# Routing phases inside a branch, one-hot columns behind the token list, and a new order of low-part work

## The chip, the cores and the metric

The kernel runs on one core of a Trainium2 chip. The metric is the time of one execution in device microseconds (us). Before the change, three runs took 881.02, 883.27 and 892.33 us; the median is 883.27 us.

## What is computed

An attention layer, a mixture of experts with capacity, and a second mixture with two experts per token follow each other.

```python
# attention with 4 sink tokens and a window of 128, (2, 8, 768, 64) -> 1536 rows of 512
scores = np.where(keep, scale * q @ k.T, -1e9); x = softmax(scores) @ v

# first mixture: 8 experts, each takes at most 192 of 1536 tokens
logits = x @ w_gate
for idx in np.argsort(-logits.flatten()):        # best (token, expert) pairs first
    tok, e = idx // E, idx % E
    if assigned[tok] >= 0 or counts[e] >= cap: continue
    assigned[tok] = e; counts[e] += 1
out[mask_e] = np.maximum(x[mask_e] @ w1[e], 0) @ w2[e]

# second mixture: the two best experts of each token, weighted by a softmax of their noisy logits
out[mask] += top2_w * (np.maximum(x[mask] @ w1[e], 0) @ w2[e])
```

## The kernel before

Every engine has its own instruction stream, written out by hand in the order in which it is to run; semaphores join the streams. **Attention** is done by a function `narrow()` per engine (used when the window is at most 128 and the sinks at most 32), or by `wide()` for any other setting. Both stand in an if/else on a register, so each engine that leaves `narrow()` jumps over the code of `wide()` (lines 625 to 629 on TensorE, 948 to 953 on ScalarE, 1211 to 1215 on VectorE).

**Routing** follows in `PHASES = 7` phases, p = 0 to 6. In a phase every open token proposes its best open expert (`V` holds the best logit of each token), and the tokens of an expert are ranked by counting for each token how many others have a greater value. VectorE (line 1263 on) makes `V`, TensorE turns it into rows (`spread_best`, line 639), ScalarE copies these into `VROW` (line 957), and VectorE compares them with each of twelve tiles of 128 tokens. For tile t the comparison has two instructions: `greater(t)` (line 1268) on columns 0 to (t+1)\*128 and the rest, here called later(t) (line 1320), on the remaining columns. Behind tile 7 come `EQ` and `EQD` (lines 1323 and 1326), for equal values. TensorE counts with one matmul group per tile (`count_tile`, line 645), against the one-hot columns `OH` that `best_columns` makes in five small linked instructions (lines 1279 to 1283).

From phase 1 on, one expert is full after each phase; k = p - 1 numbers these **jobs**. `full_expert` picks it and `SEL` marks its tokens; SyncE loads its weights (lines 338 and 341, 2 MB each); TensorE ranks the tokens (`ranks`); VectorE builds `LISTED` (line 1247); TensorE turns it into a token list (`lists`, line 679); VectorE's `tokens(k)` (lines 1253 to 1256) writes the row numbers into `TOKI`; and GpSimd, which waits for `TOKI`, issues two indirect DMAs that gather the 2 x 96 rows into `XE` (`fetch_rows`, line 420). TensorE turns these rows (`turn_rows`, line 694) once both gathers have landed, behind the count of tile 3, and then runs the job's hidden layer (line 705) between the counts of tiles 5 to 11; its output layer (line 717) runs in the next phase. VectorE waits at line 1331 for all counts before it can close a phase.

In phases 2 to 6 VectorE's order is: `V`, totals, pick, `best_columns`, `LISTED`, `greater` of tiles 0 to 7, `tokens`, later of tiles 0 to 7, `EQ`, `EQD`, then both comparisons of tiles 8 to 11. In phase 1 `tokens` stands ahead of all comparisons.

**The second mixture** runs as passes of 416 rows over the experts, eight here (the page counts 256 instructions of line 798 on XH: 8 passes x 8 hidden tiles x 4 chunks). The loop body is `one_pass`. Products are split in a high and a low part: `hidden(f)` on TensorE (line 798 to 800) leaves a tile in one of two banks, ScalarE writes the high part `HH` (line 1040), VectorE the low part `HL` (`hidden_low`, line 1363); `hidden(f)` waits for `HL` of f - 2. In between VectorE makes the low parts of the next expert's weights (`convert`, line 1358; in the seven passes that have a next expert to convert) and finds the next pass's tokens (`find_places`, `pick_lanes`, lines 1418 to 1430). `hidden_low(0)` and `hidden_low(1)` stand ahead of three register loads and a branch (lines 1547 to 1550), everything else behind them.

## Time and profile before

| | |
|---|---|
| median of 3 runs | 883.27 us |
| profiled execution, its own time | 892.69 us |
| its span, first to last instruction | 891.0 us |
| PE busy | 778.6 us (87%) |
| DVE busy | 427.9 us (48%) |
| ACT busy | 278.0 us (31%) |
| POOL busy | 180.0 us (20%) |
| chain that ended last, by engine | PE 72%, DVE 10%, POOL 6%, issue 4%, DMA 4% |

PE is TensorE's matmuls, PEld its weight loads, DVE VectorE, ACT ScalarE, POOL GpSimd; DVEq is VectorE's sequencer. The chain is followed back from the last instruction: at each step to what released it, or to the instruction ahead of it on its engine; "issue" is time in which an engine waited for nothing that the profile shows. Attention fills the span up to about 158 us, the phases lie between 158 and 430 us, the passes between 520 and 891 us.

### The profile page before, as it was taken

The numbers are of one execution on the slowest core, as the hardware profiler recorded it, in microseconds if no ns is written. First come the engines' busy times: TensorE is split into PE (matmuls) and PEld (weight loads), VectorE is DVE, ScalarE is ACT, GpSimd is POOL, SyncE is SP. The second block draws the span as 40 slices with busy tenths as digits, with TensorE's granted clock in tenths as the row PEclk, the third lists the DMA queues.
The fourth block names the chain that finished last, engine by engine and source line by source line (L and its number), as shares of the span: only waits on it lengthen the run. The fifth ranks groups of instructions, "written<-read, shape, count | busy, mean of one in ns | idle before, by whom it ended". The sixth has DMA issues, their size and how long they took to land.

```text
span 891.0 us, 16210 instructions
## 1 busy us (share of the span) xinstructions
PE 778.6 (87%) x6032; PEld 729.8 (82%) x6033; DVE 427.9 (48%) x1058; ACT 278.0 (31%) x548; POOL 180.0 (20%) x130
## 2 busy tenths in 40 slices
PE   5999999347797979798999889999999999999991
PEld 3899898337797979787899879898989898989990
DVE  4244544783928365463402655454454545454411
ACT  3345654001121212111124313434343433343310
POOL 2000000040405050513110011222222222222212
PEclk9999999657988979797989989999999999999996
DMA  9930000050515234151856325455445454431212
GB/s 220 262 132 14 37 25 25 16 189 19 207 50 195 104 123 172 55 190 37 304 222 199 97 63 157 106 156 120 155 118 156 105 156 110 152 82 38 37 38 35
DMA packets 49272, 104.20 MB, mean 117 GB/s; under 512 B 19952, under 2 KB 22000, under 8 KB 49216
## 3 DMA queue, kind: packets, MB, share of 16 engines
q1 hardware_dynamic: 40096, 79.98, 27.4%
q0 software_dynamic: 9120, 23.45, 11.1%
q8 instruction: 37, 0.61, 0.3%
q14 instruction: 19, 0.16, 0.1%
HBM read 87.64 MB, written 16.30 MB: 117 GB/s over the span
## 4 chain that ended last, share of the span: by engine, by line
PE 72%; DVE 10%; POOL 6%; issue 4%; DMA 4%; DVEq 2%; ACT 1%; POOLq 0%; SPq 0%; ACTq 0%
PE PS L705 12%; PE PS L798 11%; PE PS L800 10%; PE PS L799 10%; POOL XE L420 5%; PE PS L535 5%; PE PS L717 5%; PE PS L498 4%; PE PS L515 3%; DVE arena L1268 3%; DMA XE<-routed_rows,TOKI 3%; DVE LISTED L1247 2%; PE PS L846 2%; PE PS L653 2%; PE PS L879 1%
## 5 line engine op out<-in xcount | busy, mean ns | idle before, releaser
L420 POOL DMA_INDIRECT XE<-routed_rows,TOKI x16 | 61.0, 3812 | 319.1 <-DVE TOKI L1256 316.3
L705 PE MATMUL PS<-XTm,W 128*128 128x192 f32 x512 | 108.8, 366 | 1.0 <-ACT XTm L961 0.7
L798 PE MATMUL PS<-XH,WS_A 128*128 128x416 f32 x256 | 93.2, 364 | 11.8 <-DVE HL L1363 8.7
L705 PEld LDWEIGHTS PS<-XTm,W 128*128 128x128 f32 x512 | 94.0, 213 | 1.6 <-issue 0.9
L798 PE MATMUL PS<-HH,WS_A 128*128 128x416 f32 x256 | 91.4, 357 | 0.0
L717 PE MATMUL PS<-HTm,W 128*128 128x192 f32 x512 | 89.7, 330 | 1.4 <-issue 1.4
L800 PE MATMUL PS<-XH,WS_A 128*128 128x416 f32 x256 | 90.9, 355 | 0.0
L799 PE MATMUL PS<-XL,WS_A 128*128 128x416 f32 x256 | 90.5, 354 | 0.0
L800 PE MATMUL PS<-HH,WS_B 128*128 128x416 f32 x256 | 90.3, 353 | 0.0
L799 PE MATMUL PS<-HL,WS_A 128*128 128x416 f32 x256 | 89.6, 350 | 0.0
L717 PEld LDWEIGHTS PS<-HTm,W 128*128 128x128 f32 x512 | 82.5, 190 | 2.3 <-issue 2.2
L464 POOL DMA_INDIRECT out<-YO,TOKEN x32 | 48.6, 1520 | 133.7 <-DVE YO L1535 126.4
L442 POOL DMA_INDIRECT XG<-first_mixture,NEXT_ROW x36 | 42.3, 1176 | 151.3 <-DVE TTOK L1446 132.2
L1358 DVE TENSOR_TENSOR WS_B<-W,WS_A 128x1024 fp32r<-128x1024 f32 x32 | 39.2, 1226 | 63.5 <-ACT WS_A L986 63.5
L986 ACT ACTIVATE WS_A<-W 128x1024 fp32r<-128x1024 f32 x64 | 67.2, 1050 | 0.0
L1040 ACT ACTIVATE HH<-PS 128x416 fp32r<-128x416 f32 x64 | 33.1, 518 | 101.5 <-PE PS L800 101.5
L798 PEld LDWEIGHTS PS<-XH,WS_A 128*128 128x128 f32 x256 | 48.6, 190 | 18.6 <-DVE HL L1363 13.0
L1358 DVE TENSOR_TENSOR WS_A<-W,WS_A 128x1024 fp32r<-128x1024 f32 x32 | 39.1, 1222 | 48.2 <-ACT WS_A L986 29.3
L1134 DVE CUSTOM_DVE_ANT_0 arena<-PS,arena 128x288 f32<-128x288 f32 (+2 forms) x96 | 37.2, 423 | 42.8 <-issue 23.3
L1363 DVE SCALAR_TENSOR_TENSOR HL<-PS,HH 128x416 fp32r<-128x416 f32 x64 | 37.6, 587 | 39.3 <-ACT HH L1040 35.6
L653 PEld LDWEIGHTS PS<-OH,arena 128*128 128x128 bf16 x1008 | 35.8, 100 | 23.8 <-DVE arena L1320 20.4
L653 PE MATMUL PS<-OH,arena 128*128 128x8 bf16 x1008 | 37.1, 168 | 17.8 <-DVE arena L1320 17.5
(243 smaller groups left out, 1325.0 us busy)
## 6 DMA issues: line engine op xcount, KB each, us to landing
W<-in_moe_w SPq DMA_DIRECT2D x16, 2048.0 KB, 12.0
W<-in_moe_w SPq DMA_DIRECT2D x64, 512.0 KB, 3.6
routed_rows<-X SPq DMA_DIRECT2D x12, 260.0 KB, 2.1
arena<-in_v SPq DMA_DIRECT2D x12, 256.0 KB, 6.1
out<-ZERO POOLq DMA_DIRECT2D x1, 3072.0 KB, 10.7
arena<-in_q SPq DMA_DIRECT2D x2, 1024.0 KB, 7.8
arena<-in_k SPq DMA_DIRECT2D x2, 1024.0 KB, 8.7
arena<-in_q SPq DMA_DIRECT2D x2, 512.0 KB, 5.0
```

Source lines behind the costliest of these rows:

```text
L420: pool.indirect_dma_start(XE[:, k % 2, a, :], None, xs, bass.IndirectOffsetOnAxis(ap=TOKI[:, n:n + 1], axis=0))\
L442: pool.indirect_dma_start(XG[0:rows, g, :], None, x2, bass.IndirectOffsetOnAxis(ap=NEXT_ROW[0:rows, g:g + 1], axis=0))\
L464: pool.indirect_dma_start(out, bass.IndirectOffsetOnAxis(ap=TOKEN[0:rows, g:g + 1], axis=0), YO[0:rows, g, :], None, bounds_check=N - 1, o ...
L535: ins = pe.matmul(PS[:, 6 + m % 2, o + h * DV:o + (h + 1) * DV], PTN[:, n % 3, (2 * h + i) * P:(2 * h + i + 1) * P], VV[:, b * QT + t - 1 ...
L653: ins = pe.matmul(PS[:, 6, u * E:(u + 1) * E], CMP[:, t, u * P:(u + 1) * P], OH[:, t, :], start=False, stop=(t == NT - 1 and u == NT - 1), ...
L705: ins = pe.matmul(bank(2 + f % 2, CAP), W[:, k % 2, f // 2, col], XTm[:, c, :], start=(c == 0), stop=(c == KD - 1))
L717: ins = pe.matmul(bank(4 + d % 2, CAP), W[:, k % 2, 4 + d, f * P:(f + 1) * P], HTm[:, f, :], start=(f == 0), stop=(f == KF - 1))
L798: pe.matmul(acc, w_high, high, start=first, stop=False)
L799: pe.matmul(acc, w_high, low, start=False, stop=False)
L800: return pe.matmul(acc, w_low, high, start=False, stop=last)
L986: act.activation(high_of(j), staged(j), ACT.Copy).then_inc(sm["whigh"], 1)
L1358: dve.tensor_tensor(low_of(j), staged(j), high_of(j).bitcast(F32), ALU.subtract).then_inc(sm["wlow"], 1)
```

## The change

Three edits. First, on TensorE, ScalarE and VectorE the work from the end of attention to the middle of phase 1 is put into both arms of the branch, so that the jump over the other arm comes later: on TensorE ahead of the counts of phase 1, on VectorE ahead of `assigned(1)` (which begins with the wait of line 1331), on ScalarE ahead of phase 1's copies. Second, in phases from 1 on, VectorE's order becomes `LISTED`, `greater` of tiles 0 to 3, later(0), `tokens`, `best_columns`, and then the remaining comparisons; TensorE waits for a new semaphore `columns` ahead of the count of tile 0. Third, in the passes each `convert` goes behind the `hidden_low` that it stood ahead of, and the search for places moves by one f.

```diff
@@ TensorE
+                if t == 0:
+                    pe.wait_ge(sm["columns"], p + 1)
                 pe.wait_ge(sm["cmp"], p * NT + t + 1)
...
+            def first_routing():
+                first_total()
+                phase_lists(0)
+                phase_counts(0)
+                phase_lists(1)
+
+            pe.wait_ge(sm["narrow"], 1)
+            is_narrow = pe.value_load(narrow_i[0:1, 0:1], min_val=0, max_val=1)
+            with pe.If(is_narrow > 0):
+                narrow()
+                first_routing()
+            with pe.Else():
+                wide()
+                first_routing()
+            phase_counts(1)
+            for p in range(2, PHASES):
+                phase_lists(p)
+                phase_counts(p)
@@ VectorE
+            def later(t):
+                n = (t + 1) * P
+                if n == N:
+                    return None
+                return dve.tensor_scalar(CMP[:, t, n:N], VROW[:, n:N], V[:, t:t + 1], None, ALU.is_le)
...
+            def compared(p):
                 k = p - 1
+                if p == 0:
+                    best_values()
+                    totals_kept(p)
+                    best_columns()
+                elif p == 1:
+                    totals_kept(p)
                     full_closed()
                     full_expert(k)
                     others_open()
                     best_values()
                     listed(k)
-                    best_columns()
-                    tokens(k)
                 else:
                     best_values()
-                    totals_kept()
-                    if k >= 0:
-                        full_expert(k)
-                    best_columns()
-                    if k >= 0:
-                        listed(k)
-                for c in range(2):
-                    dve.wait_ge(sm["vrow"], p * 3 + c + 1)
-                    for t in range(c * third, (c + 1) * third):
-                        greater(t)
-                if k >= 1:
-                    tokens(k)
-                dve.wait_ge(sm["vrow"], p * 3 + 3)
-                for t in range(NT):
-                    n = (t + 1) * P
-                    if t >= 2 * third:
+                    totals_kept(p)
+                    full_expert(k)
+                    listed(k)
+                dve.wait_ge(sm["vrow"], p * 3 + 1)
+                for t in range(third):
+                    greater(t)
+                dve.wait_ge(sm["vrow"], p * 3 + 2)
+                if k < 0:
+                    for t in range(third, 2 * third):
+                        greater(t)
+                dve.wait_ge(sm["vrow"], p * 3 + 3)
+                later(0).then_inc(sm["cmp"], 1)
+                if k >= 0:
+                    tokens(k)
+                    best_columns()
+                dve.sem_inc(sm["columns"], 1)
+                for t in range(1, NT):
+                    if t >= third and (k >= 0 or t >= 2 * third):
                         ins = greater(t)
-                    if n < N:
-                        ins = dve.tensor_scalar(CMP[:, t, n:N], VROW[:, n:N], V[:, t:t + 1], None, ALU.is_le)
+                    ins = later(t) or ins
                     ins.then_inc(sm["cmp"], 1)
                     if t == 7:
...
+                        equal(p)
...
+            def first_routing():
+                nothing_assigned()
+                compared(0)
+                assigned(0)
+                compared(1)
...
+            with dve.If(is_narrow > 0):
+                narrow()
+                first_routing()
+            with dve.Else():
+                wide()
+                count[0] = reached
+                first_routing()
+            assigned(1)
+            for p in range(2, PHASES):
+                compared(p)
+                assigned(p)
@@ VectorE, one_pass
-                if more:
-                    convert(0, ex * 8 + 8 + 1)
                 for f in range(2, KF):
                     hidden_low(f, NP, sm["h2high"], t * KF + f + 1, sm["h2low"])
-                    if f == 2:
+                    if f == 3:
                         find_places(SLOT[:, :, ds(following, 1)], OFF[:, ds(t + 1, 1)], link_pass)
                         pick_lanes(slice(0, G // 2), G // 2)
-                    if f == 4:
+                    if f == 5:
                         pick_lanes(slice(G // 2, G), G // 2)
...
-                    if more and f % 2:
-                        convert(f // 2, ex * 8 + 8 + f // 2 + 1)
+                    if more and f % 2 == 0:
+                        convert(f // 2 - 1, ex * 8 + 8 + f // 2)
+                if more:
+                    convert(3, ex * 8 + 8 + 4)
```

ScalarE's part puts `spread_best(0)` into both arms and skips it in the loop over phases.

## Rows read from the trace of the kernel before

**Rows 1.** Page, the chain that ended last, shares by line.

```profile
PE PS L705 12%; PE PS L798 11%; PE PS L800 10%; PE PS L799 10%; POOL XE L420 5%; PE PS L535 5%; PE PS L717 5%; PE PS L498 4%; PE PS L515 3%; DVE arena L1268 3%; DMA XE<-routed_rows,TOKI 3%; DVE LISTED L1247 2%; PE PS L846 2%; PE PS L653 2%; PE PS L879 1%
```

**Rows 2.** Timeline, end of attention on VectorE (start, length, instruction, [idle before <- releaser]).

```profile
157.48 0.17 DVE L1169 COPY L<-PS 128x8 f32<-128x8 f32 x1 [2.49 <-PE PS L476]
...
161.10 0.07 DVE L1220 MEMSET UNA<- 128x12 f32 x1 [3.46 <-issue]
```

**Rows 3.** Timeline, phase 2: comparisons, token list, both gathers, TensorE's wait.

```profile
229.56 3.52 DVE L1268 TENSOR_SCALAR arena<-arena,V 128x128 bf16<-128x128 f32 x8
229.70 1.24 PE L679 MATMUL PS<-TOKB,LISTED 128*96 128x2 bf16 x24 [0.43 <-DVE LISTED L1247]
...
233.26 0.15 DVE L1256 CAST TOKI<-TOKF 96x2 int32<-96x2 f32 x1
...
233.68 7.21 POOL L420 DMA_INDIRECT XE<-routed_rows,TOKI  x1 [30.74 <-DVE TOKI L1256]
...
238.35 1.75 DVE L1323 TENSOR_TENSOR arena<-arena,V 128x1536 bf16<-128x1536 f32 x1
...
241.20 1.87 POOL L420 DMA_INDIRECT XE<-routed_rows,TOKI  x1 [0.30 <-issue]
241.74 0.42 DVE L1320 TENSOR_SCALAR arena<-arena,V 128x384 bf16<-128x384 f32 x1
242.07 0.88 DVE L1268 TENSOR_SCALAR arena<-arena,V 128x1280 bf16<-128x1280 f32 x1
...
245.22 1.06 PE L694 MATMUL PS<-ident,XE 96*128 96x96 f32 x5 [4.30 <-DMA XE<-routed_rows,TOKI]
```

**Rows 4.** Timeline, phase 2 on VectorE: totals, first column instruction, first instruction behind the columns.

```profile
221.87 0.17 DVE L1276 TENSOR_SCALAR TOTB<-PS 128x8 bf16<-128x8 f32 x1 [0.16 <-DVE V L1271]
...
223.62 0.25 DVE L1279 TENSOR_TENSOR EQW<-LM,V 128x96 f32<-128x96 f32 x1
...
226.67 0.17 DVE L1240 SCALAR_TENSOR_TENSOR SLOTF<-PS,SEL 128x12 f32<-128x12 f32 x1 [1.63 <-PE PS L669]
```

**Rows 5.** Timeline, phase 0: the 1280-column comparison while POOL does nothing.

```profile
176.25 0.88 DVE L1268 TENSOR_SCALAR arena<-arena,V 128x1280 bf16<-128x1280 f32 x1
```

**Rows 6.** Timeline, job 6: a gather of the same kind among small VectorE instructions.

```profile
434.74 0.93 POOL L420 DMA_INDIRECT XE<-routed_rows,TOKI  x1 [25.31 <-DVE TOKI L1256]
```

**Rows 7.** Timeline, a pass: a two-input VectorE instruction and the gather that started behind it.

```profile
594.83 1.23 DVE L1358 TENSOR_TENSOR WS_B<-W,WS_A 128x1024 fp32r<-128x1024 f32 x1 [3.63 <-ACT WS_A L986]
594.94 1.87 POOL L442 DMA_INDIRECT XG<-first_mixture,NEXT_ROW  x1 [0.30 <-issue]
```

**Rows 8.** Timeline, phase 1: token list, first gather, EQ, TensorE's and VectorE's waits.

```profile
189.43 0.16 DVE L1253 TENSOR_REDUCE TOKF<-PS 96x2 f32<-96x4 f32 x1 [0.91 <-PE PS L679]
...
190.77 10.10 POOL L420 DMA_INDIRECT XE<-routed_rows,TOKI  x1 [148.87 <-DVE TOKI L1256]
...
198.23 1.75 DVE L1323 TENSOR_TENSOR arena<-arena,V 128x1536 bf16<-128x1536 f32 x1
...
205.04 1.54 PE L694 MATMUL PS<-ident,XE 96*128 96x96 f32 x8 [8.18 <-DMA XE<-routed_rows,TOKI]
...
219.18 0.26 DVE L1331 TENSOR_REDUCE VB<-PS 128x12 f32<-128x96 f32 x1 [13.99 <-PE PS L653]
```

**Rows 9.** Timeline, passes: weight loads behind HL in pass 0 and pass 2.

```profile
534.88 0.19 PEld L798 LDWEIGHTS PS<-XH,WS_A 128*128 128x128 f32 x1 [0.73 <-DVE HL L1363]
...
621.87 0.19 PEld L798 LDWEIGHTS PS<-XH,WS_A 128*128 128x128 f32 x1 [1.39 <-DVE HL L1363]
624.25 0.19 PEld L798 LDWEIGHTS PS<-XH,WS_A 128*128 128x128 f32 x1 [0.20 <-DVE HL L1363]
```

**Rows 10.** Timeline, pass 2 on VectorE: the first instructions behind the branch.

```profile
620.09 1.23 DVE L1358 TENSOR_TENSOR WS_A<-W,WS_A 128x1024 fp32r<-128x1024 f32 x1 [2.49 <-issue]
621.23 0.58 DVE L1363 SCALAR_TENSOR_TENSOR HL<-PS,HH 128x416 fp32r<-128x416 f32 x1
```

**Rows 11.** Waits, whole span: who waited for whom, us in total, times, longest.

```profile
PEld PS L798 <- DVE HL L1363: 13.0, 16, 1.9
```

106 lines of the change are left out of this document (51 added, 55 removed).

## The prediction, made before the changed kernel ran

> **What bounds the kernel now.** I read the shares of the chain that ended last first, then the chain in order of time, then timelines of the places that the change touches. In the shares [rows 1] two thirds are TensorE's products, but GpSimd's gathers at line 420 (5%) and their landing (3%) stand in the chain too: in each phase from 1 on TensorE waits for the rows of a job, 8.18 us in phase 1 [rows 8] and 4.30 us in phase 2 [rows 3]; phases 3 to 6 repeat phase 2 within 0.1 us. In the same stretch VectorE is done long before and waits for the counts (13.99 us in phase 1 [rows 8]). In the passes TensorE runs almost without a gap; what gaps there are come from `HL`, 16 waits of 13.0 us together [rows 11], two per pass. At the end of attention VectorE stands 3.46 us idle with nothing to wait for [rows 2]: the jump over the other arm.
>
> **The jump.** VectorE's last attention instruction ends at 157.48 + 0.17 = 157.65, the first of routing starts at 161.10 [rows 2], and all of phase 0 hangs on it. In the changed kernel what is left there is a wait and an increment; the nearest row of such a place is 0.16 [rows 4]. Gain 3.46 - 0.16 = **3.3 us**. The jump is still made once on each engine. VectorE makes it ahead of the wait for the counts of phase 1, which now lasts 13.99 us; cover remains even if the counts come 8 us earlier. TensorE makes it between the token list of job 0 and the first count of phase 1, where it afterwards waits 8.18 us for rows; ScalarE's is behind phase 0's copies, with nothing to do until phase 1. Without cover each would cost its 3.46. The extra increment between later(0) and later(1) of phase 0 costs 0 to 0.16; I take 0.1.
>
> **The gathers.** What holds GpSimd decides most. Alone, a gather takes 0.93 us [rows 6]. In phase 2 the first takes 7.21 and ends at 240.89; `EQ` ended at 238.35 + 1.75 = 240.10, so it ends 0.79 behind `EQ`. The second starts at 241.20 and ends at 243.07, 0.91 behind the end of the 384-column comparison (241.74 + 0.42 = 242.16) [rows 3]. In a pass a gather that started 0.11 behind a two-input VectorE instruction (594.83, ends 596.06) ended at 596.81, 0.75 behind it [rows 7]. Three cases, one picture: early in its run a gather needs something that VectorE's SBUF instruction holds, waits for that to be let go, and then needs 0.75 to 0.91. Comparisons of 512 columns or more that follow each other never let go; `EQ` does at its end (a wait stands behind it), and so did the 384-column one. Once started, a gather slows nothing: the 1280-column comparison that ran beside the second one took 0.88 [rows 3], as it does with GpSimd idle [rows 5].
>
> The new order moves `tokens` in phases 2 to 6. Ahead of it stood eight `greater`, 3.52 us for 4608 columns; now four and later(0). From the rows of 384 and 1280 columns [rows 3] (0.33 from start to start for 384, half a nanosecond per further column) the five take 0.20 + 0.26 + 0.33 + 0.40 + 0.86 = 2.05, so `TOKI` comes 1.4 earlier; the token list is there by then (229.70 + 1.24 = 230.94, asked for at 231.6). Behind `TOKI` come the columns: 1.42 us (from 223.62 to 226.67 - 1.63 = 225.04) and 0.16 for the last wait and the increment [rows 4]. They were free there, since VectorE then waited 1.63 for ranks, and `LISTED` is no earlier for their leaving. The first gather starts 233.68 - 233.41 = 0.27 behind `TOKI`, among small instructions as in [rows 6], and ends at about +1.20 to +1.27. The second starts 0.30 later, at +1.50 to +1.57. The columns begin 0.08 ahead of `TOKI`'s end, so later(1), 1280 columns, starts at -0.08 + 1.42 + 0.16 = +1.50. That is close, but a gather's claim comes behind its start, and 0.11 behind was too late in [rows 7]. I take it that the second gather loses. From later(1) to `EQ` no instruction has under 512 columns, so it waits for `EQ`'s end. `EQ` ends later by the columns: 240.10 + 1.55 = 241.65. The second gather then ends at 241.65 + 0.79 = 242.44 instead of 243.07 and lands as long after as now (245.22 - 243.07 = 2.15). Gain 0.6, five times: **3.0 us**. Ends for this step: 0 (it also misses `EQ`'s end) and 4.30 per phase (it gets in).
>
> Phase 1: the token list arrives at 189.43, after a wait of 0.91 [rows 8]; the columns leave the stretch ahead of that wait and 2.05 us of comparisons take their place, so `TOKI` stays. `EQ` then starts at 198.23 - 2.05 + 1.55 = 197.73 and ends at 199.48. The first gather ended 200.87 - 199.98 = 0.89 behind it; now the second does, at 200.37, where it ended at 205.04 - 2.15 = 202.89. Gain **2.5 us**; ends 0.5 and 8.18.
>
> TensorE's new wait: behind it are queued an output tile, the logits, the counts and the turning of rows. The columns are ready 0.8 earlier than later(0) was (it ran behind `tokens` before), so nothing is late; if they were, 4.30 us of waiting for rows would cover it. VectorE's last comparison comes 1.55 later, against the 13.99 that it waits afterwards.
>
> **The passes.** In pass 2 VectorE comes out of its branch at 620.09, does a `convert`, and starts `HL(2)` at 621.23 [rows 10], 1.14 later than it could; TensorE stands 1.39 for it, and 0.20 for the next [rows 9]. With the order changed `HL(2)` starts at 620.09. Pass 0 waits 0.73 [rows 9], all of which goes; passes 1 to 6 wait more than 1.14 (13.0 less 8 times 0.20 and the 0.73 of each end pass leaves 9.9, or 1.7 each), so each gains 1.14; pass 7 has no convert and gains nothing. 0.7 + 6 x 1.14 = 7.5. The second wait goes in all eight, since places are no longer searched ahead of `HL(3)`; half of the 0.20 is hard to see on TensorE's own rate, so 0.9 in all. Together **8.4 us**. What is late next: `HL(4)` behind the search (0.8) and `pick_lanes` (1.2), due one hidden tile (2.3) after `HL(3)`, some 0.6 to spare. Ends: 0 and 11.4 (all first waits).
>
> **Sum:** 3.3 - 0.1 + 3.0 + 2.5 + 8.4 = 17.1 us off the profiled execution (892.69, span 891.0), to 875.6. That execution lies 9.4 above the median; what is removed is waits, whose lengths do not hang on that, so I take the same off the median: 883.27 - 17.1 = **866 us**, 1.9% less. About 2% is what a measurement of this kernel can tell from no change; the forecast lies at that bound.
>
> **Rivals.** *The second gather gets in ahead of later(1).* Then both land during the count of the first tiles, and TensorE's wait goes: 4.3 x 5 + 8.2 = 29.7 instead of 5.5, so 842. For it: the 0.0 to 0.07 us between the two starts; against it: [rows 7]. Some phases may do it and others not. The Trainium skill ("SBUF — State Buffer", section "Who interferes with whom") says that whichever of VectorE, in a two-port mode, and GpSimd starts first gets the shared ports for its whole instruction while the other blocks; by it the first gather would hold up the columns, the second would precede later(1), and the time would be this rival's 842. The row of 0.88 beside a running gather [rows 3, 5] disagrees with it. Chance 0.18.
>
> *The passes give nothing*: the wait comes back at `HL(4)` or at the picked rows. The sum is then 8.7, or 875. Against it the 0.6 to spare. Chance 0.12.
>
> *Slower: VectorE's way through the loop grows.* Its code moves; between `HL(1)` and the first instruction behind the branch it now idles 2.49 [rows 10]. If a jump there cost as much as that of [rows 2], 3.46 more, `HL(2)` would come 2.3 later than now in seven passes and 3.46 later in the last: 19.6 lost, net of the 8.7 and the 0.9 of the second waits 10 us slower, 893. It turns the sign from about 2.1 us more per pass on (17.1 over eight). Against it: the loop shows no such length now. The Trainium skill ("Runtime: NRT & Kernel Launch", section "Instruction fetch mechanics") says that a taken branch out of the fetched window waits for a fetch; the 3.46 agrees, and no row shows where the loop would lie. Chance 0.04.
>
> **Numbers.** Forecast 0.62, of itself 861 to 872; the rest 0.04, spread. Range 854 to 877: it takes in the rival of 875 and a partial slip of the gathers, and leaves out the full one and the slower case. Faster by over 2% (below 865.6): two fifths of the forecast and all of the first rival, 0.45; within 2% 0.52; slower 0.03.
>
> **What would show it.** After: VectorE's idle behind line 1169 under 0.3; the second gather of phase 2 starting near `TOKI` + 1.5 and ending 0.8 behind `EQ`, its length near 8 us (rival: 1 us); TensorE's wait at line 694 still about 4.4; the waits for `HL` from 13.0 down to about 4. A wait at line 694 under 1 us, or waits for `HL` that stay, makes the prediction wrong.

## The result, and the profile after

The changed kernel takes **826.27 us** (median of four: 819.26, 820.90, 831.64, 832.90) beside 887.3 us of the kernel before; the ratio is 0.9246, 95% interval 0.9121 to 0.937. A second, longer comparison gave 822.96 against 880.42, ratio 0.9359 (0.9322 to 0.9395). The first ratio leaves out the two longer runs of the changed kernel; the two medians by themselves give 0.931. The forecast was 866, its range 854 to 877: the gain was underestimated by 40 us.

The end of attention moves by up to 15 us from one execution to another whatever the kernel (VectorE's last instruction ends between 142.40 and 157.78 in the runs below); the profiled execution of before (892.69) has a long attention, that of after (819.26, span 817.6) a short one, so the two are compared from the end of attention on.

| stretch | before, us | after, us | difference | forecast |
|---|---|---|---|---|
| last attention instruction of VectorE to the first gather of phase 1 | 157.65 to 190.77: 33.12 | 144.67 to 173.87: 29.20 | -3.9 | -3.2 |
| first gather of phase 1 to that of phase 2 | 42.91 | 37.60 | -5.3 | -2.5 |
| phase 2 to 6, and from 6 to the next gather | 40.44, 40.69, 40.83, 40.91, 38.19 | 32.86, 32.85, 32.85, 32.86, 31.58 | -38.1 | -3.0 |
| from there to the first product of the passes | 434.74 to 523.33: 88.59 | 374.47 to 459.96: 85.49 | -3.1 | 0 |
| the passes | 367.67 | 357.64 | -10.0 | -8.4 |
| sum | | | -60.4 | -17.1 |

So the miss is one row of the table, the five stretches from phase 2 on. On the page of the changed kernel the gathers are gone from the lines listed for the chain that ended last, where they stood with 5% before [rows 1], and all of GpSimd has 1%; the other two lines are their group after and before (busy, mean ns of one | idle before it): 0.98 us on average instead of 3.81.

```profile
PE 82%; DVE 8%; issue 2%; DMA 2%; ACT 2%; DVEq 1%; POOL 1%; POOLq 0%; SPq 0%; ACTq 0%
L420 POOL DMA_INDIRECT XE<-routed_rows,TOKI x16 | 15.7, 983 | 270.0 <-DVE TOKI L1274 267.2
L420 POOL DMA_INDIRECT XE<-routed_rows,TOKI x16 | 61.0, 3812 | 319.1 <-DVE TOKI L1256 316.3
```

The timeline of the changed kernel (start, length, engine, line; in brackets the idle time before it), first the end of attention, then phase 2. It answers to [rows 2] and [rows 3].

```profile
144.50 0.17 DVE L1192 COPY L<-PS 128x8 f32<-128x8 f32 x1 [3.11 <-PE PS L476]
144.85 0.07 DVE L1238 MEMSET UNA<- 128x12 f32 x1 [0.18 <-DVE L L1192]
...
211.04 0.15 DVE L1274 CAST TOKI<-TOKF 96x2 int32<-96x2 f32 x1
...
211.47 0.97 POOL L420 DMA_INDIRECT XE<-routed_rows,TOKI  x1 [35.11 <-DVE TOKI L1274]
...
212.27 0.26 DVE L1312 TENSOR_TENSOR OH<-EQW,UNA 128x96 bf16<-128x96 f32 x1
...
212.69 1.64 DVE L1290 TENSOR_SCALAR arena<-arena,V 128x1280 bf16<-128x1280 f32 x2 [0.16 <-DVE OH L1312]
212.75 0.97 POOL L420 DMA_INDIRECT XE<-routed_rows,TOKI  x1 [0.30 <-issue]
...
219.11 0.86 PE L690 MATMUL PS<-ident,XE 96*128 96x96 f32 x8
219.80 0.75 PE L649 MATMUL PS<-OH,arena 128*128 128x8 bf16 x24
220.69 1.54 PE L701 MATMUL PS<-XTm,W 128*128 128x192 f32 x8
```

The jump is gone from the end of attention (0.18 of idle time instead of 3.46). The second gather starts 0.06 **behind** later(1) and is not held at all: 0.97 us, beside 0.93 for one alone [rows 6]. TensorE turns the rows at 219.11 without a wait, where it waited 4.30 before [rows 3].

What the wait had cost is more than the 4.30. The stretches of the kernel before in phase 2 (length, busy us and instructions of PE, PEld, DVE, ACT, POOL, then TensorE's granted clock as a share of full speed, DMA share, GB/s):

```profile
233.68:240.90 7.22, 6.44 (x88) 6.21 (x88) 7.18 (x10) 1.81 (x5) 7.21 (x1) 0.98 0.24 96
240.90:245.20 4.30, 0.03 (x1) 0.00 (x0) 4.30 (x8) 0.12 (x1) 3.70 (x2) 0.50 0.34 93
245.20:250.00 4.80, 4.72 (x40) 4.62 (x41) 0.17 (x2) 0.98 (x2) 1.05 (x2) 0.50 0.30 85
250.00:274.12 24.12, 23.65 (x252) 22.43 (x249) 11.10 (x35) 4.88 (x14) 0.00 (x1) 0.98 0.38 144
233.68:274.12 40.44, 34.84 (x378) 33.27 (x378) 22.75 (x53) 7.79 (x21) 11.96 (x5) 0.87 0.34 123
```

and the same phase of the changed kernel:

```profile
211.47:244.33 32.86, 32.23 (x380) 31.03 (x379) 22.80 (x53) 7.70 (x20) 6.36 (x4) 1.00 0.42 157
```

While TensorE waited, and for 4.8 us behind it, the granted clock was 0.50 (1.2 GHz); in the changed kernel it is 1.00 (2.4 GHz) through the whole phase. The 7.58 us that a phase lost split into idle time of TensorE, 40.44 - 34.84 = 5.60 against 0.63, so 4.97, and busy time, 34.84 - 32.23 = 2.61: the rows were turned in 1.54 and are now in 0.86, and the first hidden tile took 2.90 (247.44) and now takes 1.54 (220.69). The kernels that hold gathers in phases 2 to 6 (before, and 9 to 12 below) show a granted clock of 0.87 or 0.88 in each of these stretches. A low clock does not need such a wait, though: kernels 1, 14 and 15 below each have one phase of 35.6 us at 0.90, 2.7 to 2.8 us longer than their others, without any wait for rows in it.

TensorE's own waits after (us in total, times, longest): one wait for rows is left, in phase 1, and for `HL` the weight loads (PEld) wait 2.5, where they had 13.0 [rows 11].

```profile
PE PS L690 <- DMA XE<-routed_rows,TOKI: 4.4, 1, 4.4
PEld PS L817 <- DVE HL L1415: 2.5, 5, 0.9
PE PS L817 <- DVE HL L1415: 0.7, 2, 0.5
```

### The profile page after: what moved, and what is told of

Read it like the earlier page. It is cut to its first block, busy times and chain, and to the rows that moved or that the text cites. A ratio compares the mean times of both kernels' runs of the same rounds, so it can differ in the third digit from the quotient of the medians.

```text
span 817.6 us, 16224 instructions
## 1 busy us (share of the span) xinstructions
PE 745.6 (91%) x6032; PEld 703.4 (86%) x6033; DVE 427.8 (52%) x1058; ACT 277.8 (34%) x548; POOL 142.7 (17%) x130
## 4 chain that ended last, share of the span: by engine, by line
PE 82%; DVE 8%; issue 2%; DMA 2%; ACT 2%; DVEq 1%; POOL 1%; POOLq 0%; SPq 0%; ACTq 0%
PE PS L817 12%; PE PS L819 11%; PE PS L818 11%; PE PS L701 11%; PE PS L713 8%; PE PS L535 5%; PE PS L498 4%; PE PS L515 3%; DVE LISTED L1265 3%; PE PS L865 2%; PE PS L649 2%; PE PS L898 2%; PE PS L476 2%; PE PS L725 2%; PE PS L542 1%
## 5 line engine op out<-in xcount | busy, mean ns | idle before, releaser
L701 PE MATMUL PS<-XTm,W 128*128 128x192 f32 x512 | 98.0, 340 | 1.4 <-ACT XTm L983 0.7
L701 PEld LDWEIGHTS PS<-XTm,W 128*128 128x128 f32 x512 | 84.2, 194 | 2.0 <-issue 1.9
L420 POOL DMA_INDIRECT XE<-routed_rows,TOKI x16 | 15.7, 983 | 270.0 <-DVE TOKI L1274 267.2
L1544 DVE TENSOR_TENSOR XL<-PS,XH 128x416 fp32r<-128x416 f32 x36 | 21.0, 591 | 62.8 <-ACT XH L1058 61.8
L1068 ACT ACTIVATE YT<-PS 128x416 f32<-128x416 f32 x32 | 16.6, 518 | 107.8 <-PE PS L819 107.8
```

Of the source, the lines that this page charges most:

```text
L701: ins = pe.matmul(bank(2 + f % 2, CAP), W[:, k % 2, f // 2, col], XTm[:, c, :], start=(c == 0), stop=(c == KD - 1))
```

## The experiments

Each kernel is read by the same three stretches: J, from the end of VectorE's attention to the first gather of phase 1; P, from there to the first product of the passes; Q, the passes. "Gathers" are the lengths of the first gather in phase 1 and in phase 2, "phase" the time between the first gathers of phases 2 and 3. All columns are of one profiled execution of each kernel; phase 1 alone differs by up to 1.4 us between executions that share its instructions (37.60 in the changed kernel, 36.54 in its repeat, 36.19 in kernel 14).

| kernel | time | gathers | phase | J | P | Q |
|---|---|---|---|---|---|---|
| before | 892.69 | 10.10, 7.21 | 40.44 | 33.1 | 332.6 | 367.7 |
| after | 819.26 | 1.02, 0.97 | 32.86 | 29.2 | 286.1 | 357.6 |
| 1 columns ahead | 833.83 | 1.49, 1.37 | 32.93 | 30.7 | 287.3 | 356.4 |
| 2 tokens late | 848.33 | 1.01, 0.97 | 39.83 | 29.4 | 302.2 | 357.2 |
| 3 two waits more | 828.69 | 1.01, 1.49 | 32.93 | 30.7 | 282.4 | 357.6 |
| 4 two of five behind | 817.05 | 1.47, 1.35 | 32.94 | 30.1 | 283.2 | 357.2 |
| 5 unbroken | 837.24 | 1.51, 1.36 | 33.59 | 30.6 | 290.4 | 356.8 |
| 6 old order | 827.45 | 1.51, 1.49 | 33.86 | 30.7 | 290.1 | 357.4 |
| 7 later(0) behind | 820.02 | 1.51, 1.50 | 32.93 | 30.6 | 282.5 | 357.6 |
| 8 before, one increment | 852.97 | 10.12, 1.50 | 33.80 | 32.5 | 294.8 | 367.4 |
| 9 before, wait moved | 883.39 | 10.12, 7.22 | 41.31 | 32.5 | 335.2 | 366.6 |
| 10 old order, no increment | 865.90 | 8.08, 7.22 | 40.55 | 30.7 | 330.5 | 357.9 |
| 11 increment inside | 876.52 | 1.39, 7.21 | 40.99 | 33.0 | 328.2 | 366.2 |
| 12 increment ahead | 892.24 | 10.12, 7.21 | 41.07 | 33.0 | 335.1 | 366.6 |
| 13 increment before `TOKI` | 856.75 | 10.12, 1.50 | 33.90 | 32.8 | 298.1 | 367.6 |
| 14 old passes | 829.28 | 1.02, 0.97 | 32.86 | 29.4 | 288.3 | 365.3 |
| 15 old jump | 819.80 | 1.02, 0.97 | 32.85 | 32.3 | 284.9 | 358.5 |
| 16 late weights | 816.77 | 1.02, 0.97 | 32.85 | 29.4 | 280.1 | 358.0 |

### Is it the columns' place?

The first theory was the prediction's own picture with another outcome: the five small instructions of the columns are a window in which GpSimd gets in, and without it the gathers are held again. Four kernels move the columns or the tokens.

**1. Columns ahead of `LISTED` again**, everything else as changed.

```diff
+                    best_columns()
                     listed(k)
...
                 if k >= 0:
                     tokens(k)
-                    best_columns()
                 dve.sem_inc(sm["columns"], 1)
```

> The changed kernel with the five column instructions back ahead of the token list (in phases 2 to 6 ahead of LISTED, in phase 1 behind it), all else kept, the earlier place of tokens too. Theory W (the columns behind TOKI are a window in which VectorE leaves GpSimd alone, and both gathers go through in it): without the window later(1) starts on TOKI's heels, the first gather is held until EQ ends, 6 to 7 us, TensorE's wait at the turning of rows comes back in phases 2 to 6 with 3 to 5 us, a phase takes about 40 us again instead of 32.9, and the time is about 40 us over the changed kernel (about 860). Theory T (what counts is that tokens stands 1.4 us earlier): gathers stay near 1 us and the time stays at 820 to 830.

The timeline of this kernel in phase 2:

```profile
223.74 0.15 DVE L1274 CAST TOKI<-TOKF 96x2 int32<-96x2 f32 x1
223.81 2.27 DVE L1290 TENSOR_SCALAR arena<-arena,V 128x1280 bf16<-128x1280 f32 x3
224.17 1.37 POOL L420 DMA_INDIRECT XE<-routed_rows,TOKI  x1 [32.63 <-DVE TOKI L1274]
```

The gather starts 0.36 behind a comparison of 1280 columns, with comparisons up to `EQ` behind it, as it did in the kernel before behind later(0) [rows 3]. There it took 7.21, here 1.37: it is let in at the end of that one comparison (0.88 long [rows 3], so at about 224.69, and 0.85 later it is done). P is that of the changed kernel. The theory of the window fell; so did, as a rule for every run of comparisons, the prediction's that those of 512 columns or more never let go.

**2. Tokens behind all eight `greater`**, later(0) and the rest behind the columns.

```diff
-                if k < 0:
+                if k != 0:
                     for t in range(third, 2 * third):
                         greater(t)
...
-                later(0).then_inc(sm["cmp"], 1)
+                if k < 1:
+                    later(0).then_inc(sm["cmp"], 1)
                 if k >= 0:
                     tokens(k)
                     best_columns()
                 dve.sem_inc(sm["columns"], 1)
+                if k >= 1:
+                    later(0).then_inc(sm["cmp"], 1)
```

> The changed kernel with tokens in phases 2 to 6 at its old place behind eight greater and ahead of later(0), the columns still behind it. TOKI comes about 1.4 us later. Theory W: both gathers still take about 1 us and land by 1.4 us later than in the changed kernel, some 1 us before TensorE gets to turn the rows, so the time stays within 3 us. Theory T: the gathers are held again, and 20 to 40 us come back.

Gathers short, phases long (39.83, 35.41, 37.09 and 36.81 from phase 2 on), so neither theory fits: TensorE now waits for comparisons such as later(0), that of tile 0, 25.1 us in 13 waits, where the changed kernel has 13.8 in 8. What the new order does buy, it seems, is that later(0) comes ahead of the columns.

```profile
PE PS L649 <- DVE arena L1290: 25.1, 13, 4.5
PE PS L690 <- DMA XE<-routed_rows,TOKI: 3.3, 1, 3.3
```

**3. Kernel 1 with VectorE waiting for its own later(1) and later(3).**

```diff
                     ins.then_inc(sm["cmp"], 1)
+                    if k >= 0 and t in (1, 3):
+                        dve.wait_ge(sm["cmp"], p * NT + t + 1)
```

> As the kernel with the columns ahead, but in phases from 1 on VectorE waits for the end of later(1) and of later(3) before it goes on (two waits on its own semaphore, under 0.1 us each), as it does behind EQ. Theory G (a gather gets in wherever VectorE lets its instruction end before it issues the next): the first gather is let in behind later(1) or later(3), about 1 to 2 us behind TOKI, and ends within 3 us; the second behind later(3) or at EQ. If both get in the time is within 5 us of the changed kernel; if only the first, the second ends 0.8 behind EQ and the time is about 40 over. Rival (an idle window is needed, a mere end of an instruction does not do): as with the columns ahead, the first gather takes 6 to 7 us.

The second gather of phase 2 became shorter (1.02 to 1.05 instead of 1.42), the phase did not (32.93). Kernels 3, 4 and 7 have 3 to 4 us less in P than the changed kernel; a repeat of the changed kernel had 284.8 for its 286.1, so some 2 us of that may be real. They lie in phase 1 (34.64 to 36.12 instead of 37.60 and 36.54) and behind the first gather of job 6 (83.7 to 84.0 instead of 85.5 and 85.3); why is open.

**4. Three of the columns' five instructions ahead of `LISTED`, two behind the tokens.**

```diff
                     full_expert(k)
+                    first_three()
                     listed(k)
...
                     tokens(k)
-                    best_columns()
+                    last_two()
```

> The changed kernel with three of the five column instructions ahead of the token list and two behind it: the window behind TOKI shrinks from 1.5 to about 0.6 us. The first gather starts 0.28 behind TOKI, inside the window; the second starts about 0.6 us after later(1) has begun. As predicted for the change itself (a gather that comes behind a run of comparisons waits for EQ): the second takes about 7 us, TensorE waits 3 to 5 us per phase, 30 to 40 us more than the changed kernel. As phase 1 of the changed kernel showed (second gather 0.74 behind the start of later(1), let in at its end): the second takes 1.1 to 1.4 us, and the time stays within 3 us.

The same again: 32.94 a phase, no gather held up to `EQ`. How many small instructions stand behind the tokens does not matter.

### Is it the order of the comparisons?

What was left between kernel 1 and the kernel before in phase 2: `greater` of tiles 4 to 7 between the later ones, the place of later(0), and the increment of `columns`, which stands between the tokens and the next comparison. All three start from kernel 1.

**5. `greater` of tiles 4 to 7 ahead of the tokens**, so that later(1) to later(7) follow each other unbroken.

```diff
-                if k < 0:
+                if k != 0:
                     for t in range(third, 2 * third):
                         greater(t)
```

> As the kernel with the columns back ahead of LISTED (first gather of phase 2 1.37 us, one phase 32.93), but greater of tiles 4 to 7 stand ahead of the tokens, so that behind the tokens later(1) to later(7) follow each other without a greater between them, then EQ. Theory R (the run decides: in the kernel before the gather was held because behind the tokens came nothing but later comparisons up to EQ): the first gather of phase 2 takes 6 to 7 us again, TensorE waits about 4 us for rows in each phase, a phase takes about 40 us, and the time is about 865. Theory L (the place of later(0) decides: it stands ahead of the tokens here too) and theory S (the new increment of columns between tokens and comparisons decides: it is there too): the gather takes 1.0 to 1.5 us, a phase 33 to 34 us, the time is about 822 to 835.

**6. VectorE's order of before in phases 2 to 6**: as 5, and later(0) behind tokens and increment.

```diff
-                later(0).then_inc(sm["cmp"], 1)
+                if k < 1:
+                    later(0).then_inc(sm["cmp"], 1)
                 if k >= 0:
                     tokens(k)
                 dve.sem_inc(sm["columns"], 1)
+                if k >= 1:
+                    later(0).then_inc(sm["cmp"], 1)
```

> VectorE's order of the kernel before in phases 2 to 6 (columns, LISTED, greater of tiles 0 to 7, tokens, later 0 to 7, EQ), with the new jump and the new order of the passes kept, and with the increment of columns left between tokens and later(0). Theories R and L (order): the first gather of phase 2 takes about 7 us, ends 0.8 behind EQ, a phase takes 40 to 41 us, TensorE waits about 4.3 us for rows in each; time about 865 to 880. Theory S (the increment lets the gather in): the gather takes 1.0 to 1.5 us, and a phase takes 33 to 37 us (later(0) is late for TensorE, as in the kernel with tokens behind all greater).

**7. As 1, with later(0) behind the tokens and the increment.** Its diff is that of 6 without that of 5.

> As the kernel with the columns back ahead of LISTED, but with tokens ahead of later(0): greater 0 to 3, tokens, increment, later 0 to 3, then greater and later of tiles 4 to 7 in turn, EQ. Theory L (later(0), 1408 columns, started just behind the tokens keeps GpSimd out): the first gather takes about 7 us, a phase 40. Theories R and S: the gather is let in at the end of later(0) or later(1), 1.0 to 1.5 us, a phase takes 33 us, time 815 to 835.

No order holds the gather: 1.36, 1.49 and 1.50 us. Kernel 6 is the sharpest, since VectorE's instructions from `LISTED` to `EQ` are those of the kernel before, to 0.01 us. Its timeline of phase 2:

```profile
214.45 0.15 DVE L1274 CAST TOKI<-TOKF 96x2 int32<-96x2 f32 x1
214.52 5.12 DVE L1290 TENSOR_SCALAR arena<-arena,V 128x1408 bf16<-128x1408 f32 x8
214.88 1.49 POOL L420 DMA_INDIRECT XE<-routed_rows,TOKI  x1 [33.34 <-DVE TOKI L1274]
```

Eight comparisons in 5.12 us, 5.11 before; the gather 0.36 behind later(0) in both; 1.49 here, 7.21 there [rows 3]. The theories of the order fell.

### Is it the increment?

**8. The kernel before with one instruction more.**

```diff
                 if k >= 1:
                     tokens(k)
+                    dve.sem_inc(sm["columns"], 1)
                 dve.wait_ge(sm["vrow"], p * 3 + 3)
```

> The kernel before, with one instruction more: VectorE increments a semaphore that nobody waits for, between tokens(k) and the first comparison behind it, in phases 2 to 6 (phase 1 has its tokens at another place and gets one as well, behind all greater comparisons). Theory S (the increment between the token list and the comparisons is what lets the gather in): the first gather of phase 2 takes 1.0 to 1.5 us instead of 7.2, the phase falls from 40.4 to 33 to 34 us, the time by about 30 us, to 850 to 862. Rivals W (the place of the wait for the last third of VROW) and P (something else of the changed program): the gather takes 7.2 us, the time stays at 881 to 892.

(On phase 1 the expectation describes the kernel wrongly: as the diff shows, the increment stands in phases 2 to 6 only, so phase 1 is a control.) The timeline of GpSimd, phases 1 and 2:

```profile
189.07 10.12 POOL L420 DMA_INDIRECT XE<-routed_rows,TOKI  x1 [146.61 <-DVE TOKI L1256]
...
233.29 1.50 POOL L420 DMA_INDIRECT XE<-routed_rows,TOKI  x1 [32.03 <-DVE TOKI L1256]
235.10 1.09 POOL L420 DMA_INDIRECT XE<-routed_rows,TOKI  x1 [0.31 <-issue]
```

and its stretch from there to the next phase's gather:

```profile
233.29:267.09 33.80, 32.40 (x378) 31.02 (x378) 22.68 (x53) 7.69 (x21) 5.67 (x4) 1.00 0.41 148
```

Without the increment the gather takes 10.12, with it 1.50. P falls by 332.6 - 294.8 = 37.8 us: one increment that nobody waits for, added to the kernel before, gives most of what the whole change gives in routing (46.5).

**9. The kernel before with the wait for the last third of `VROW` ahead of the tokens**, since kernels 1 to 7 have it there, and no increment.

```diff
+                dve.wait_ge(sm["vrow"], p * 3 + 3)
                 if k >= 1:
                     tokens(k)
-                dve.wait_ge(sm["vrow"], p * 3 + 3)
```

> The kernel before, with one instruction moved: the wait for the last third of VROW stands ahead of tokens(k) instead of between tokens(k) and later(0). No increment is added. Theory W: the first gather takes 1.0 to 1.5 us, the time falls by about 30. Theories S and P: it takes 7.2, the time stays at 881 to 892.

**10. Kernel 6 with the increment moved ahead of `LISTED`**, so that nothing stands between tokens and later(0).

```diff
                     best_columns()
+                    dve.sem_inc(sm["columns"], 1)
                     listed(k)
...
                     tokens(k)
-                dve.sem_inc(sm["columns"], 1)
```

> The changed kernel with VectorE's old order of phases 2 to 6, whose first gather took 1.49 us with the increment of columns between tokens and later(0); here the increment stands behind the columns, ahead of LISTED, so that nothing stands between tokens and later(0). Theory S: the gather takes about 7.2 us again, ends 0.8 behind EQ, a phase 40 us, the time 860 to 880. Theories W and P: it stays at 1.5 us, a phase at 33.9, the time at 815 to 835.

GpSimd in phase 2 of kernel 9, then of kernel 10:

```profile
224.37 7.22 POOL L420 DMA_INDIRECT XE<-routed_rows,TOKI  x1 [32.24 <-DVE TOKI L1256]
```

```profile
216.81 7.22 POOL L420 DMA_INDIRECT XE<-routed_rows,TOKI  x1 [30.82 <-DVE TOKI L1274]
```

Put in, the increment opens the way (8); the wait's place does not (9); taken out, the way closes again, with 30.2 us of waiting for rows in six waits (10). That is shown both ways. Kernel 10, a changed kernel whose first gathers stay held, takes 865.90, where the forecast was 866; that is a coincidence, since the forecast had the second gathers held and not the first.

Phase 1 of kernels 1 and 10 is a second pair, in the changed kernel's order of comparisons: VectorE's instructions from the tokens on are the same, but in 10 the increment stands ahead of the tokens instead of behind them. The first gathers there, which start 1.01 and 0.99 behind later(1):

```profile
188.37 1.49 POOL L420 DMA_INDIRECT XE<-routed_rows,TOKI  x1 [146.37 <-DVE TOKI L1274]
```

```profile
175.85 8.08 POOL L420 DMA_INDIRECT XE<-routed_rows,TOKI  x1 [133.69 <-DVE TOKI L1274]
```

### Where must it stand?

Three more kernels put the increment at other places of the kernel before.

**11. Phase 1: between tokens and greater(0). Phases 2 to 6: between later(3) and later(4).**

```diff
                     best_columns()
                     tokens(k)
+                    dve.sem_inc(sm["columns"], 1)
...
                     ins.then_inc(sm["cmp"], 1)
+                    if k >= 1 and t == 3:
+                        dve.sem_inc(sm["columns"], 1)
```

> The kernel before, with VectorE's one increment (nobody waits for it) at two other places: in phase 1 between tokens and greater(0), where the first gather took 10.1 us without one; in phases 2 to 6 not behind the tokens but between later(3) and later(4), in the middle of the run of comparisons that held the first gather for 7.2 us. Theory S1 (behind an increment every end of a comparison lets GpSimd in, until VectorE next stands still): the gather of phase 1 takes 1.0 to 2.0 us, those of phases 2 to 6 are let in at the end of later(3) or later(4) and take 3.5 to 4.1 us, the phases are 3 to 4 us shorter than before (36 to 37.5). Theory S2 (only the boundary at the increment itself lets it in): phases 2 to 6 as in S1, but in phase 1, where the gather is issued about 1 us behind the increment, it takes about 10 us as before. Theory T (the increment only works right behind the tokens): phases 2 to 6 stay at 7.2 us and 40.4.

**12. Phase 1: between greater(3) and greater(4). Phases 2 to 6: ahead of the tokens and of their wait.**

```diff
                         greater(t)
+                        if k == 0 and t == 3:
+                            dve.sem_inc(sm["columns"], 1)
                 if k >= 1:
+                    dve.sem_inc(sm["columns"], 1)
                     tokens(k)
```

> The kernel before, with the increment ahead of tokens instead of behind it in phases 2 to 6 (behind greater(7), ahead of the wait for the list), and in phase 1 between greater(3) and greater(4), with the gather long issued. Theories S1 and S2 (what counts is an increment between comparisons behind the gather's start): phases 2 to 6 stay as before, 7.2 us and 40.4 us a phase; in phase 1 the gather is let in at the end of greater(3) to greater(5) and takes 2 to 3 us instead of 10.1. If instead the mere presence of one more increment in the phase does it, the gathers of phases 2 to 6 take 1.5 us.

**13. Phase 1: between greater(0) and greater(1). Phases 2 to 6: inside tokens, behind the wait for `TOKF`, ahead of `TOKV` and `TOKI`.**

```diff
+                if 1 <= k <= 5:
+                    dve.sem_inc(sm["columns"], 1)
                 dve.tensor_copy(TOKV[:, 2 * k:2 * k + 2, :], ...
...
                         greater(t)
+                        if k == 0 and t == 0:
+                            dve.sem_inc(sm["columns"], 1)
```

> The kernel before, with the increment again at two other places: in phases 2 to 6 inside tokens, behind TOKF and its wait, ahead of TOKV and TOKI; in phase 1 between greater(0) and greater(1), 0.3 us behind TOKI and 0.7 ahead of the gather's start. Theory A (an increment anywhere between VectorE's last real wait and the start of the gather lets it in): all first gathers take 1.0 to 2.0 us, a phase 33.8, the time about 845 to 857. Theory T (it must stand right behind TOKI, ahead of the first comparison): phase 1 stays at 10.1 us and phases 2 to 6 at 7.2, the time at 881 to 892. Mixed outcomes (one place works, the other not) tell which side of TOKI or of the first comparison counts.

GpSimd in phases 1 and 2 of kernels 11, 12 and 13:

```profile
180.48 1.39 POOL L420 DMA_INDIRECT XE<-routed_rows,TOKI  x1 [137.97 <-DVE TOKI L1256]
...
217.60 7.21 POOL L420 DMA_INDIRECT XE<-routed_rows,TOKI  x1 [34.46 <-DVE TOKI L1256]
```

```profile
188.98 10.12 POOL L420 DMA_INDIRECT XE<-routed_rows,TOKI  x1 [147.06 <-DVE TOKI L1256]
...
233.04 7.21 POOL L420 DMA_INDIRECT XE<-routed_rows,TOKI  x1 [31.87 <-DVE TOKI L1256]
```

```profile
189.33 10.12 POOL L420 DMA_INDIRECT XE<-routed_rows,TOKI  x1 [147.08 <-DVE TOKI L1258]
...
233.55 1.50 POOL L420 DMA_INDIRECT XE<-routed_rows,TOKI  x1 [32.03 <-DVE TOKI L1258]
```

None of the expected pictures came out whole, but together the six places draw a line. The increment worked wherever it stood between the wait behind `TOKF` and the **first** comparison behind it: right behind `TOKI` (8; phase 1 of 11) and ahead of `TOKI` (phases 2 to 6 of 13). (In these kernels a wait for `VROW` follows it, at which VectorE does not stand; 9 moved that of phases 2 to 6 and changed nothing.) It did not work ahead of the wait behind `TOKF` (12; phase 1 of 10), nor one, four or more comparisons into the run, whether the gather came before it (phases 2 to 6 of 11) or 0.7 us behind it (phase 1 of 13). Up to `EQ`, behind which VectorE waits, a run of comparisons that has begun without it is not opened any more; one that has begun with it opens at the end of the comparison that a gather meets: in kernel 6 the second gather started during later(2) and was 1.10 long. Why an increment there does this, no run shows; nor whether another instruction that does no work would do the same. Nor is the size of the comparisons ruled out for runs without an increment: every gather held up to `EQ` had only comparisons of 512 columns or more behind its start, while the run of tiles 8 to 11, which begins without an increment too, let the second gather of the kernel before in at the end of the one of 384 [rows 3].

### The other terms

**14. The passes' order of before in the changed kernel.**

```diff
+                if more:
+                    convert(0, ex * 8 + 8 + 1)
                 for f in range(2, KF):
                     hidden_low(f, NP, sm["h2high"], t * KF + f + 1, sm["h2low"])
-                    if f == 3:
+                    if f == 2:
...
-                    if more and f % 2 == 0:
-                        convert(f // 2 - 1, ex * 8 + 8 + f // 2)
-                if more:
-                    convert(3, ex * 8 + 8 + 4)
+                    if more and f % 2:
+                        convert(f // 2, ex * 8 + 8 + f // 2 + 1)
```

> The changed kernel with the passes' order of before (each convert ahead of the hidden_low that it now stands behind, the search one f earlier). If the new order is what shortened the passes: the passes take 367 to 368 us instead of 357.6, the waits of TensorE for HL are back at about 13 us in 16 waits, first gather to end is 653 to 654 instead of 643.7. Rival (the passes are shorter because of something ahead of them): the passes stay at 357 to 359.

Q rises from 357.6 to 365.3. The waits of TensorE's weight loads for `HL` come back, 10.8 us in 14 waits; after has 2.5 in 5, before 13.0 in 16 [rows 11]. The new order is worth 7.6 us here; between the two kernels it was 10.0, and rows of the table with the old order (365.3 to 367.7) and with the new one (356.4 to 358.5) never overlap.

```profile
PEld PS L817 <- DVE HL L1415: 10.8, 14, 1.7
PE PS L817 <- DVE HL L1415: 6.9, 7, 1.3
```

**15. The first two phases behind the branch again**, on all three engines.

```diff
             with dve.If(is_narrow > 0):
                 narrow()
-                first_routing()
             with dve.Else():
                 wide()
-                count[0] = reached
-                first_routing()
+            first_routing()
```

> The changed kernel with the first two phases back behind the branch (jump at the end of attention), everything else as changed. If the jump is worth what the trace of before shows: VectorE idles 3.4 to 3.5 us between its last attention instruction and the first of routing, and from the end of attention to the first gather of phase 1 it takes 3.2 to 3.5 us more than in the changed kernel; from the first gather on nothing changes (643 to 645). Rival (the jump comes back somewhere else in the changed kernel): TensorE's later jump shows, and this kernel is not longer from the end of attention to the first count of phase 1.

VectorE's timeline of this kernel at the end of attention:

```profile
142.23 0.17 DVE L1190 COPY L<-PS 128x8 f32<-128x8 f32 x1 [2.49 <-PE PS L476]
145.46 0.07 DVE L1236 MEMSET UNA<- 128x12 f32 x1 [3.07 <-issue]
```

J is 32.3 instead of 29.2, the jump is worth 3.1 us there. From the first gather to the end the two take 643.4 and 643.7, but not part by part: here phase 1 takes 34.64 (37.60 in the changed kernel, 36.54 in its repeat), and phase 4 takes 35.62 instead of 32.85, at a granted clock of 0.90 and without a wait for rows. The jump that the changed kernel makes in phase 1 is seen: TensorE stands 5.25 ahead of its first counts, which start 3.26 behind the first gather, here 0.54. The rows land later still (182.97), and TensorE waits for them in both, so the jump itself is covered; whether it takes back part of the 3.1 in the rest of phase 1 is open.

**16. The second weight load of job 0 behind job 0's gathers.** The one wait for rows that is left lies in phase 1, where the gathers land beside two loads of 2 MB.

```diff
+                if k == 0:
+                    sp.wait_ge(sm["xe0"], 32)
                 sp.dma_start(W[:, k % 2, 4:8, :], m1_w2...
```

> The changed kernel, with one edit: SyncE issues the second weight load of job 0 (2 MB) only once both gathers of job 0 have landed. Theory D (the 7.7 us that the landing takes in phase 1 come from the weights that are being loaded beside it): the landing takes 5 to 6 us, TensorE's 4.42 us of waiting for rows in phase 1 fall to under 2.5, and first gather to end goes from 643.7 to about 640 to 641. Rival (the landing is long for another reason, or the first weight load of 2 MB alone does it): the wait stays at 4 to 4.5, 643.7 stays; or the output of job 0 then waits for the late weights and the time is longer.

The wait falls from 4.4 (3.3 in the repeat) to 1.7, the median landing of the two gathers from 7.4 to 3.6 us (DMA issues around phase 1, after and then this kernel):

```profile
XE<-routed_rows,TOKI POOLq DMA_INDIRECT x2, 7.4
```

```profile
XE<-routed_rows,TOKI POOLq DMA_INDIRECT x2, 3.6
```

From first gather to end it takes 638.1 us instead of 643.7 (642.0 in the repeat): the weights did stretch the landing. As the best version that the runs point to it was timed beside the changed kernel.

> The changed kernel as it is, timed beside the kernel of the late weights on one chip: 819 to 833 us.

> The changed kernel with the second weight load of job 0 behind its gathers, timed: from the trace of its single run phase 1 is 4.4 us shorter (33.81 instead of 38.23), and first gather to end 638.1 instead of 643.7 us; expected 4 to 6 us below the changed kernel beside it. Rival: the two cannot be told apart, since executions of either kernel lie at two levels some 12 us apart.

The changed kernel took 822.96 (820.38 to 830.74, ratio 0.9359, 0.9322 to 0.9395), this one 825.64 (818.24 to 833.12, ratio 0.9369, 0.9328 to 0.9409). By time they cannot be told apart. In their profiled executions J, P and Q add up to 671.4 and 667.2, so the 4.2 us are there in routing, under a spread of attention that is larger.

## Why the prediction was wrong

**The jump: right.** 3.3 less 0.1 was forecast, 3.1 measured by undoing it (15). The idle time behind the last attention instruction is 0.18, 0.16 was taken. TensorE's later jump is covered by the wait for rows, as named; whether phase 1 pays for it otherwise is open (15).

**The tokens' and columns' times: right.** `TOKI` to first gather 0.28 (0.27 forecast), end of the first gather at +1.25 (1.20 to 1.27), start of the second at +1.56 (1.50 to 1.57), start of later(1) at +1.50 (1.50).

**"I take it that the second gather loses": wrong, the step that failed.** It starts 0.06 behind later(1) and is not held, and in phases 2 to 6 the wait for rows is gone, which the prediction had named as a sign of being wrong. The rule was taken from one row of a pass, where 0.11 behind was too late [rows 7]; whether the few hundredths, the other instruction met there (two inputs) or the increment makes the difference, no run shows. And where a gather did lose, the price was not the one forecast: **"From later(1) to `EQ` no instruction has under 512 columns, so it waits for `EQ`'s end"**. In phase 1 of the changed kernel the second gather started 0.74 behind later(1), far too late, and took 1.16 us; in kernel 1 both lost and took 1.37 and 1.42. Three cases of before were read as a law on the length of VectorE's instructions; what the runs show in its place is that the beginning of the run decides, with comparisons of the same lengths (8, 10, 13). The new increment of `columns` was costed as time, 0 to 0.16, and for nothing else; it stands at the place that counts. Whether the second gather of phases 2 to 6 would also have got through in the changed order without any increment no run shows; a gather that started 0.99 behind later(1) did not (8.08, phase 1 of 10).

The rival was given 0.18 and 842. Its outcome is what happened in phases 2 to 6, though the gather started behind later(1) and not ahead of it; in phase 1 4.4 of the 8.2 us of waiting are left. The Trainium skill ("SBUF — State Buffer", section "Who interferes with whom") says that a GpSimd instruction that comes behind one of VectorE in a two-port mode is blocked for the whole of that one instruction. That agrees with kernel 1 (let in at that comparison's end), and disagrees with the kernel before, where nine in a row held the gather. Nor did the first gather hold up the columns: beside it they took 0.25 and 0.26 us each, as in the kernel before with GpSimd idle.

**What a removed wait is worth: too small, in forecast and rival alike.** Both counted the wait itself, 4.30 a phase. A phase gave 7.58, since 2.61 of it was TensorE at 1.2 GHz behind the wait, as the granted clock of 0.50 shows. With 5 x 2.6 more the rival's 842 would have been 829. Another 3.1 us came between the phases and the passes, to which no term was given: the hidden layer of job 6 took 13.36 us before and takes 10.64, both with 64 products and the same 0.67 of idle time ahead of them. That is TensorE's clock too (granted 0.79 and 1.00 over that layer), but it is not shown to come of a removed wait: kernels 6, 13 and 14 hold no gather in phases 2 to 6 and took 12.71, 12.79 and 12.23. With this term the rival would stand at 826, the measured time, in part by luck, since it counts 8.2 in phase 1, where 5.3 came.

**Phase 1: right in sign, short in size.** 2.5 forecast, 5.3 measured (6.4 with the repeat). The gathers no longer wait for `EQ`, but their landing beside the weights takes a median of 7.4 us, which keeps 4.4 of the 8.2 us wait (16).

**The passes: right.** 8.4 forecast, 10.0 between the two kernels, 7.6 by undoing it (14); the waits for `HL` fell from 13.0 to 2.5, about 4 was forecast.

## What to carry to other kernels

When one engine's instruction takes eight times its usual length beside another engine, do not stop at a rule read from a few rows: add or move one instruction of no work (here an increment) ahead of the run that holds it, since a run's beginning can decide, and not its instructions' sizes alone. Price a wait of TensorE with the stretch behind it, read from the granted clock, not by its own length. A step that is costed as "0.1 us, nothing else" deserves a look at which pair of neighbours it comes between.

## What the runs showed of the hardware

- A semaphore increment between the last wait at which VectorE stands and the first of a run of comparisons lets GpSimd's indirect gather in at the end of the comparison it meets (1.4 to 1.5 us) instead of behind the whole run (7.2 and 10.1 us). VectorE's own times hardly change: eight comparisons take 5.11 us without it and 5.12 with it.
- In the middle of the run, or ahead of that wait, the same increment does nothing (7.21, 8.08 and 10.12 us).
- A wait of TensorE of 4.30 us came with a granted clock of 0.50 in it and in the 4.8 us behind it, and the phase was 7.6 us longer in all. Single phases of three kernels ran at 0.90 without such a wait and were 2.7 to 2.8 us longer.
- Gathers of 96 rows land in a median of 7.4 us beside 2 x 2 MB of weights, and in 3.6 us when the second load waits for them.
